# Second layer's projection turned: gated values stationary, output weights moving

### What does this kernel compute?

```python
# attention -> x, 2304 tokens x 512
def _moe_ref(x, w_gate, w_val, w_out):          # first layer, d_ff = 1536
    gate = 1.0 / (1.0 + np.exp(-(x @ w_gate)))
    return (gate * (x @ w_val)) @ w_out
def _moe2_ref(x, w_gate, w_val, w_out):         # second layer
    g = x @ w_gate
    silu = g * (1.0 / (1.0 + np.exp(-g)))
    return (silu * (x @ w_val)) @ w_out         # 2304 x 512
```

### What was edited?

In the steps whose hidden features belong to the second layer (`rowwise`), a slot takes 128 tokens of `h_mat` as weights and moves all 512 columns of `o_mat`, so a pair of steps has six slots of six matmuls with 512 columns where it had eight of six with 384. Each step then has slots 0, 1 and 2 and no slot 3. `y_sum` holds 128 tokens x 512 in each of six chunks, and VectorE adds 128x512 at a time. The output is laid out as tokens x 512. At the end the last chunk is made in two halves of 256 columns, and its second half is stored on ScalarE's queue. The first layer's projection is as it was.

```diff
-END_BANKS = (4, 0, 1, 2, 3, 5, 4, 0)
+END_BANKS = (4, 0, 1, 2, 3)
+LAST_BANKS = (5, 4)
+CHUNKS = PAIR // P
+ROW_HALF = DM // 2
+ROWWISE = FB * PASSES
+def rowwise(E):
+    return E >= ROWWISE
+def y_before(F):
+    return 4 * (F - 2) if F <= ROWWISE + 2 else 4 * ROWWISE + 3 * (F - ROWWISE - 2)
...
+        y_rows = y_sum[:].rearrange("p c t -> p (c t)").rearrange("p (j n) -> p j n", n=DM)
...
+            def store_rows(p, j):
+                first = PAIR * (p - PASSES) + P * j
+                sp.wait_ge(y_added, y_before(FB * (p + 1)) + j + 1)
+                sp.dma_start(out[first:first + P, :], y_rows[:, j, :]).then_inc(row_stored[j], 16)
             def store_last():
-                c, t = DC - 1, PASSES - 1
-                for i in range(2):
-                    sp.wait_ge(y_added, 4 * STEPS - 1 + i)
-                    sp.dma_start(out[c, :, PAIR * t + HALF * i:PAIR * t + HALF * (i + 1)], y_sum[:, c, HALF * i:HALF * (i + 1)]
-                                 ).then_inc(y_stored[c], 16)
+                j, first = CHUNKS - 1, TOKENS - P
+                sp.wait_ge(y_added, y_before(STEPS) + CHUNKS)
+                sp.dma_start(out[first:first + P, 0:ROW_HALF], y_rows[:, j, 0:ROW_HALF]).then_inc(row_stored[j], 16)
...
+            j, first = CHUNKS - 1, TOKENS - P
+            act_e.wait_ge(y_added, y_before(STEPS) + CHUNKS + 1)
+            act_e.dma_start(out[first:first + P, ROW_HALF:], y_rows[:, j, ROW_HALF:]).then_inc(row_stored[j], 16)
...
+            def add_rows(F, slot, bank=None):
+                j, n, p = 3 * (F % 2) + slot, y_before(F) + slot, F // FB
+                src = ps[:, ROT_BANKS[n % 2] if bank is None else bank, :]
+                dst = y_rows[:, j, :]
+                dve.wait_ge(y_done, n + 1)
+                if F % FB // 2 == 1:
+                    if p == PASSES:
+                        for c in range(DM * j // PAIR, (DM * (j + 1) - 1) // PAIR + 1):
+                            dve.wait_ge(y_stored[c], 16 * PASSES)
+                    else:
+                        dve.wait_ge(row_stored[j], 16 * (p - PASSES))
+                    nc.vector.tensor_copy(dst, src).then_inc(y_added, 1)
+                else:
+                    dve.wait_ge(y_added, n - 5)
+                    nc.vector.tensor_tensor(dst, src, dst, ALU.add).then_inc(y_added, 1)
+            def add_last(i):
+                j, n, cols = CHUNKS - 1, y_before(STEPS) + CHUNKS - 1, slice(ROW_HALF * i, ROW_HALF * (i + 1))
+                dst = y_rows[:, j, cols]
+                dve.wait_ge(y_done, n + 1 + i)
+                dve.wait_ge(y_added, n - 5)
+                nc.vector.tensor_tensor(dst, ps[:, LAST_BANKS[i], cols], dst, ALU.add).then_inc(y_added, 1)
+            def add_slot(F, slot):
+                if not rowwise(F - 2):
+                    add_y(F, slot)
+                elif slot < 3:
+                    add_rows(F, slot)
...
                 if f in HI_AT and p < LAST_PASS:
                     split_b(p + 1, HI_AT[f])
-                add_y(F, 2)
+                add_slot(F, 2)
                 dve.wait_ge(sig_done, F + 1)
...
-                add_y(F, 3)
+                add_slot(F, 3)
...
+            def rows_of_y(E, j, bank, start, stop, a=0, b=DM):
+                dst, r = ps[:, bank, a:b], E % RING
+                w = o_mat[:, r].rearrange("p s c n -> p s (c n)")[:, :, a:b]
+                x = h_mat[:, r, :, P * j:P * (j + 1)]
+                nc.tensor.matmul(dst, x[:, 0, :], w[:, 0, :], start=start, stop=False)
+                nc.tensor.matmul(dst, x[:, 0, :], w[:, 1, :], start=False, stop=False)
+                return nc.tensor.matmul(dst, x[:, 1, :], w[:, 0, :], start=False, stop=stop)
             def project(F, slot):
-                if F < 2:
+                E = F - F % 2 - 2
+                if F < 2 or (rowwise(E) and slot == 3):
                     return
-                k, n, E = 4 * (F % 2) + slot, 4 * (F - 2) + slot, F - F % 2 - 2
+                n = y_before(F) + slot
+                k = n - y_before(F - F % 2)
+                part, bank = rows_of_y if rowwise(E) else part_of_y, ROT_BANKS[n % 2]
                 if n < 2:
                     pe.wait_ge(combined, UNITS)
                     pe.wait_ge(pt_ready, 4 * UNITS)
...
-            F, E = STEPS, STEPS - 2
+            E, n = STEPS - 2, y_before(STEPS)
             hidden_ready(E)
-            for k in range(6):
-                if k == 0:
-                    pe.wait_ge(y_added, 4 * (F - 2) - 1)
-                if k == 1:
-                    pe.wait_ge(value_done, 2 * F)
-                if k == 5:
-                    pe.wait_ge(y_added, 4 * (F - 2))
-                part_of_y(E, k, END_BANKS[k], True, False)
+            for j in range(CHUNKS - 1):
+                if j == 0:
+                    pe.wait_ge(y_added, n - 1)
+                if j == 1:
+                    pe.wait_ge(value_done, 2 * STEPS)
+                rows_of_y(E, j, END_BANKS[j], True, False)
             hidden_ready(E + 1)
-            for k in range(6):
-                part_of_y(E + 1, k, END_BANKS[k], False, True).then_inc(y_done, 1)
-            for k in range(6, 2 * DC):
-                pe.wait_ge(y_added, 4 * (F - 2) + k - 5)
-                part_of_y(E, k, END_BANKS[k], True, False)
-                part_of_y(E + 1, k, END_BANKS[k], False, True).then_inc(y_done, 1)
+            for j in range(CHUNKS - 1):
+                rows_of_y(E + 1, j, END_BANKS[j], False, True).then_inc(y_done, 1)
+            for i in range(2):
+                pe.wait_ge(y_added, n + i)
+                cols = ROW_HALF * i, ROW_HALF * (i + 1)
+                rows_of_y(E, CHUNKS - 1, LAST_BANKS[i], True, False, *cols)
+                rows_of_y(E + 1, CHUNKS - 1, LAST_BANKS[i], False, True, *cols).then_inc(y_done, 1)
```

More of the change, by code:

```diff
@@ L232, in build @@
         y_stored = [sem(f"y_stored{c}") for c in range(DC)]
+        row_stored = [sem(f"row_stored{j}") for j in range(CHUNKS)]
+        y_rows = y_sum[:].rearrange("p c t -> p (c t)").rearrange("p (j n) -> p j n", n=DM)
         both = ps[:, SIG_BANK:SIG_BANK + 2, 0:HALF]
@@ L313, in reload_o @@
                 n = nth(F)
-                sp.wait_ge(y_done, 4 * (F - 2))
+                sp.wait_ge(y_done, y_before(F))
                 sp.wait_ge(o_stored[F % RING], 16 * (n // FB + 1) * (FB // RING))
@@ L337, in store_y @@
             def store_y(p, c):
[L339 to L342, removed]
-            def store_last():
-                c, t = DC - 1, PASSES - 1
-                for i in range(2):
-                    sp.wait_ge(y_added, 4 * STEPS - 1 + i)
-                    sp.dma_start(out[c, :, PAIR * t + HALF * i:PAIR * t + HALF * (i + 1)], y_sum[:, c, HALF * i:HALF * (i + 1)]
-                                 ).then_inc(y_stored[c], 16)
+                sp.wait_ge(y_added, y_before(FB * (p + 1)) + 2 * (c + 1))
+                sp.dma_start(act[1, c, :, PAIR * p:PAIR * (p + 1)], y_sum[:, c, :]).then_inc(y_stored[c], 16)
+            def store_rows(p, j):
+                first = PAIR * (p - PASSES) + P * j
+                sp.wait_ge(y_added, y_before(FB * (p + 1)) + j + 1)
+                sp.dma_start(out[first:first + P, :], y_rows[:, j, :]).then_inc(row_stored[j], 16)
+            def store_last():
+                j, first = CHUNKS - 1, TOKENS - P
+                sp.wait_ge(y_added, y_before(STEPS) + CHUNKS)
+                sp.dma_start(out[first:first + P, 0:ROW_HALF], y_rows[:, j, 0:ROW_HALF]).then_inc(row_stored[j], 16)
             sp.dma_start(consts[:], constants).then_inc(const_in, 16)
@@ L391, in _ @@
                     load_a(nth(F + 1) + 2)
[L392 to L395, removed]
+                if 0 < p <= PASSES:
+                    if f in (1, 2):
+                        store_y(p - 1, 2 * f - 1)
+                    if f < 2:
+                        store_y(p - 1, 2 * f)
+                if p > PASSES and f < 3:
+                    store_rows(p - 1, 2 * f)
+                    store_rows(p - 1, 2 * f + 1)
                 if fresh(F):
@@ L401, in _ @@
                     keep_a(F + 1)
-            for c in range(DC - 1):
-                store_y(LAST_PASS, c)
+            for j in range(CHUNKS - 1):
+                store_rows(LAST_PASS, j)
             store_last()
             for c in range(DC):
-                sp.wait_ge(y_stored[c], 16 * (LAYERS * PASSES + (c == DC - 1)))
+                sp.wait_ge(y_stored[c], 16 * PASSES)
+            for j in range(CHUNKS):
+                sp.wait_ge(row_stored[j], 16 * (PASSES + (j == CHUNKS - 1)))
             for i in range(2):
@@ L623, in split_o @@
                 if F >= RING:
-                    act_e.wait_ge(y_done, 4 * (F - 2))
+                    act_e.wait_ge(y_done, y_before(F))
                 if n >= RING:
@@ L822, in add_y @@
                     return
-                k, n = 4 * (F % 2) + slot, 4 * (F - 2) + slot
-                src = ps[:, ROT_BANKS[slot % 2] if bank is None else bank, 0:HALF]
```

(48 more changed lines are left out.)

### What does the profiler show before the change?

One profiled execution on the slowest core, in us unless ns is written; L12 is line 12 of the kernel. 1 busy time (PEld: TensorE's weight loads), 2 busy tenths in 40 slices (PEclk: granted clock), 3 DMA queues, 4 the chain that ended last, 5 costly groups with the idle time before them and its releaser, 6 DMA issues.

```text
span 971.0 us, 16780 instructions
## 1 busy us (share of the span) xinstructions
PE 954.4 (98%) x6206; PEld 918.7 (95%) x6206; DVE 740.5 (76%) x1257; ACT 340.1 (35%) x861; POOL 310.4 (32%) x280
## 2 busy tenths in 40 slices
PE   8999899999999999999999999999999999999998
PEld 5777678999999999999999999999999999999998
DVE  5899967877767677667677788788787887777776
ACT  6798964444212122121122344442221222111111
POOL 4525758998500300003001678885003000000000
PEclk9899999999999999999999999999999999999999
DMA  7466449876796555776555787766965555765552
GB/s 280 155 235 224 159 157 358 329 299 262 300 358 230 195 205 219 283 262 234 196 195 195 263 324 281 291 261 244 347 233 195 203 207 218 269 232 205 195 195 87
DMA packets 44522, 232.60 MB, mean 240 GB/s; under 512 B 4768, under 2 KB 6048, under 8 KB 35232
## 3 DMA queue, kind: packets, MB, share of 16 engines
q1 hardware_dynamic: 44448, 231.63, 64.0%
HBM read 160.83 MB, written 70.78 MB: 239 GB/s over the span
## 4 chain that ended last, share of the span: by engine, by line
PE 88%; POOL 3%; DVE 3%; DMA 2%; issue 2%; ACT 1%; SPq 0%; POOLq 0%; DVEq 0%
PE ps L1106 17%; PE ps L1107 17%; PE ps L1108 17%; PE ps L1115 10%; PE ps L1117 10%; PE ps L1116 10%; PE ps L936 1%; DMA a_kept<-a_mat 1%; PE ps L973 1%; PE ps L930 1%; DMA x_raw<-activations 1%; DVE p_loc L748 1%; POOL x_raw L492 1%; PE ps L1003 1%; PE ps L1036 1%
## 5 line engine op out<-in xcount | busy, mean ns | idle before, releaser
L1106 PE MATMUL ps<-b_mat,a_mat 128*128 128x384 f32 x1008 | 337.7, 335 | 2.4 <-POOL a_mat L457 1.9
L1107 PE MATMUL ps<-b_mat,a_mat 128*128 128x384 f32 x1008 | 336.8, 334 | 0.0
L1108 PE MATMUL ps<-b_mat,a_mat 128*128 128x384 f32 x1008 | 336.8, 334 | 0.0
L694 ACT ACTIVATE ps<-gate 128x768 f32<-128x768 f32 x72 | 58.8, 816 | 400.4 <-DVE gate L875 400.3
L1106 PEld LDWEIGHTS ps<-b_mat,a_mat 128*128 128x128 f32 x1008 | 189.2, 188 | 4.7 <-POOL a_mat L457 2.8
L1115 PE MATMUL ps<-h_mat,o_mat 128*128 128x384 f32 x576 | 192.9, 335 | 0.3 <-DVE h_mat L817 0.2
L1117 PE MATMUL ps<-h_mat,o_mat 128*128 128x384 f32 x576 | 192.4, 334 | 0.0
L1116 PE MATMUL ps<-h_mat,o_mat 128*128 128x384 f32 x576 | 192.4, 334 | 0.0
L1107 PEld LDWEIGHTS ps<-b_mat,a_mat 128*128 128x128 f32 x1008 | 189.2, 188 | 0.0
L1108 PEld LDWEIGHTS ps<-b_mat,a_mat 128*128 128x128 f32 x1008 | 189.2, 188 | 0.0
L833 DVE TENSOR_TENSOR y_sum<-ps,y_sum 128x384 f32<-128x384 f32 x240 | 132.8, 554 | 65.1 <-PE ps L1117 65.1
(11 more groups left out here) (91 smaller groups left out, 1156.1 us busy)
## 6 DMA issues: line engine op xcount, KB each, us to landing
a_mat<-a_kept SPq DMA_DIRECT2D x48, 1792.0 KB, 7.2
a_kept<-a_mat SPq DMA_DIRECT2D x24, 1792.0 KB, 7.6
o_mat<-o_kept SPq DMA_DIRECT2D x48, 512.0 KB, 7.5
a_raw<-in_w_in SPq DMA_DIRECT2D x24, 512.0 KB, 3.8
o_kept<-o_mat SPq DMA_DIRECT2D x24, 512.0 KB, 3.8
qk_in<-in_qk_t SPq DMA_DIRECT2D x16, 576.0 KB, 5.5
x_raw<-activations SPq DMA_DIRECT2D x5, 1536.0 KB, 11.6
o_raw<-in_w_out SPq DMA_DIRECT2D x24, 256.0 KB, 2.9
```

What stands on the lines that cost most here:

```text
L694: nc.scalar.activation(both, gate[:], ACT.Sigmoid).then_inc(sig_done, 1)
L1106: nc.tensor.matmul(dst, w[:, 0, :], x[:, 0, :], start=(c == 0), stop=False)
L1107: nc.tensor.matmul(dst, w[:, 0, :], x[:, 1, :], start=False, stop=False)
L1108: last = nc.tensor.matmul(dst, w[:, 1, :], x[:, 0, :], start=False, stop=(c == 1))
```

### How long did it take before?

| | |
|---|---|
| time, median of 3 runs (lowest to highest) | 970.88 us (969.59 to 972.11) |
| the profiled execution's own time | 972.81 us |
| its span, first to last instruction | 971.0 us |
| granted TensorE clock, mean share of full speed | 0.995 |
| TensorE busy | 954.4 us, 98% |
| VectorE busy | 740.5 us, 76% |
| ScalarE busy | 340.1 us, 35% |
| GpSimd busy | 310.4 us, 32% |
| share of TensorE in the chain that ended last | 88% |
| TensorE idle ahead of the projection's matmuls (L1115) | 0.3 us |

### What happened to the run time?

The kernel now needs 1.1% more time.

The changed kernel takes 982.9 us (median of 4 runs, 981.55 to 983.5), the kernel before in the same comparison 970.74 us (4 runs, 969.59 to 972.11). The ratio is 1.0109 with a 95% interval of 1.0084 to 1.0135: slower by about 1%.

A forecast was written before the change was run, and what follows sets the result against it. TensorE was taken to set the time, its layer-two matmuls following without a gap. 970.9 + 8.5 (stall) - 1.4 (fewer matmuls) - 0.3 (end) = 977.7 us; the forecast said 977.3 us, range 973.5 to 980.5.

The forecast's parts named there:

- The sum of the slack: Slot 0 of even layer-two steps, TensorE waiting for VectorE's low part: 0.52 - 1.04 + 0.16 - 0.14 = -0.50 us.
- 0.52 us of slack: Before the change, the matmul behind the low part starts 0.66 us after it; 0.14 us where the wait just binds.
- 1.04 for the missing slot: Taking out slot 3, six matmuls, brings TensorE's waiting matmul in slot 0 forward by 1.04 us.
- the longer first half: The first half of slot 0, ahead of the waiting matmul, gets longer and gives 0.16 us of slack back.
- the wider addition: VectorE's addition of slot 2 reads 512 columns, so the multiplication starts about 0.61 us after it instead of 0.47, 0.14 later.
- a stall of 0.50 us in each of 17 pairs: TensorE waits for the low part in slot 0 of even layer-two steps, 8.5 us in all.
- the credit of 1.4 us for fewer matmuls: Six fewer matmuls in each of 36 steps, at a fixed 0.013 us each, give 2.9 us; half was taken.
- if it grows with the columns, nothing: Case where the 0.013 us per matmul beyond the column time grows with the columns: fewer matmuls give back nothing.
- the 0.3 us that were forecast: At the kernel's end, the shorter last addition and store may give 0.3 us.
- The time of the missing slot was eaten there, as forecast: At the kernel's end, the same wait for the low part eats what the missing slot frees.

### Why the prediction had the direction and the cause right, and the size wrong

**The main cause is a wait that the change creates on TensorE, 8.4 of the 8.7 us between the two traces.** Slot 0 of each even step of layer two waits for VectorE's low part of the step before. Before, the matmul behind that wait stood 0.66 us behind the end of the low part; without slot 3 TensorE reaches it earlier, and it stalls, 0.51 us in a pair read from start to start. Moving slot 0 behind P5, on both engines, and nothing else took a pair of steps from 23.43 to 22.92 us (22.88 before the change), the second layer's steps from 398.90 to 390.54 us and the time to 972.27 us, where the kernel before has 972.81 us on that chip and the changed one 981.59 us. Shortening VectorE's chain instead, by multiplying before slot 2 is added, gave 973.9 us. Two remedies at different ends of the same wait, on two engines, each bring the time back.

**The sum of the slack was right.** The prediction took 0.52 us of slack, took away 1.04 for the missing slot, gave 0.16 back for the longer first half and took 0.14 for the wider addition: a stall of 0.50 us in each of 17 pairs, 8.5 us. Measured: 0.51 us in a pair from start to start, 8.36 us in all. The count is off by one, and luck hides it: the first of the 17 has no stall, since the step ahead of it still has its slot 3, while two others stall longer, by 0.57 and 0.83 us (666.23 to 666.91 and 642.46 to 643.42 in the timeline after, each with the 0.11 us behind it). The single terms hold: six wide matmuls take 1.39 us, so the half is 0.70 instead of 0.52; the multiplication starts 0.60 us after the addition (896.20 to 896.80), where 0.61 was estimated.

**The step that failed is the credit of 1.4 us for fewer matmuls**, half of the 2.9 us that a fixed price of 0.013 us in each would have given back. Nothing came back. 384 columns take 0.173 us from start to start, 512 take 0.232 (1.39 / 6), and 384 to 512 alone would make 0.231. With slot 0 moved, so with the wait gone, a pair of steps took 22.92 us against 22.88 before: not shorter but 0.04 us longer. The prediction named this case ("if it grows with the columns, nothing") and then split the difference without a row that bore on it.

The end gave the 0.3 us that were forecast, only in part for the reason given: from the last multiplication by the sigmoid to the end of the span 12.96 us became 12.60. The last addition gives 0.14 of this (256 columns, 0.42 us, instead of 384, 0.56). The rest comes from TensorE, which has fewer columns left behind the last low part (10752 instead of 11520, by the price above 0.35 us). The time of the missing slot was eaten there, as forecast, but mostly by another wait: TensorE stands 0.68 us for VectorE's last value (967.80 to 968.71, where 0.23 is usual). From the end of the last addition to the end of the span it is 2.44 us before (968.56 to 971.0) and 2.58 after (977.12 to 979.7), so no gain of ScalarE's queue is to be seen; the store alone wasn't tried.

The sum of the prediction's terms was 977.7 us, and the 977.3 us that it forecast lie 0.4 below that with no reason given. With the wait at 8.4 us and all the rest behind the second multiplication at 0.1 (403.04 us to the end of the span before, 403.15 with the wait gone), it would have been 979.4 us from 970.9, within its range of 973.5 to 980.5. The first medians stand 12.2 us apart (970.74 and 982.9 us), the second pair 8.8 us (972.81 and 981.59 us), and the two traces 8.7 us. So the credit explains 1.4 us of the 5.6 between forecast and first median, and some 3.5 us are left over beyond the mechanism. The likely source is scatter of the part ahead of layer two, which came 3.4 us earlier in one execution of the changed kernel than in another; no trace of a slower execution shows it, and its cause stays open. The range was drawn about the mechanism alone and left too little for scatter.

### What carries over to other kernels?

A slot of independent work between the producer's last input and the consumer's wait is slack, whatever else it was for; when a change merges slots, add up again, from start to start, what stands between the two on each engine, and see which wait binds after it. When the slack is gone, look first at order: here 0.5 us a pair came back by putting the waiting slot six matmuls later, or by letting VectorE take the operation on the chain before one that nobody waits for. Fewer and wider matmuls save nothing by themselves unless a row shows that the price per matmul is fixed.

### What did the runs show of the hardware that was not expected?

The price of a matmul from start to start, at the full clock in this kernel, went almost with its columns. From the end of the changed kernel's timeline of TensorE (start, duration, engine, line, operation, tiles):

```profile
975.08 0.28 PE L1191 MATMUL ps<-o_mat,h_mat 128*128 128x256 f32 x1
...
976.27 0.28 PE L1192 MATMUL ps<-o_mat,h_mat 128*128 128x256 f32 x1
```

Ten matmuls of 256 columns take 1.19 us, 0.119 each; 384 columns take 0.173 (before, twelve from 899.13 to 901.21) and 512 take 0.232, which is 0.465, 0.451 and 0.453 ns a column. From 256 to 384 columns something is saved per column, from 384 to 512 nothing.

The Trainium skill, in the page "TensorE: Matmul & The Clock Gate", section "Back-to-back issue gap", gives N / 2.4 + 2.5 ns as the gap of an isolated matmul on a warm array, an estimate of 162.5 ns at 384 columns and 215.8 at 512, and about 131 ns at 512 for a sustained stream of weight loads and matmuls. This kernel is such a stream, and its 173.3 and 231.7 ns lie above all of these; they differ by 58 ns where the formula has 53. The measurement decides. The Trainium skill, in the page "Perfetto Trace Analysis", section "Matmuls", says that larger matmuls are more efficient when they are possible; between 384 and 512 columns no run here shows it.

A wait costs more than the gap: it also costs the overlap of the weight load. In the changed kernel, with `h_mat` as weights, the load of the waiting matmul started with the matmul itself, at 901.25, and the next start came 0.34 us later instead of 0.23: 0.11 of the 0.51 us of the stall. This doesn't come from `h_mat` being the weights. In one of the few pairs where the same wait binds before the change, with `h_mat` as the operand that moves, the load starts with the matmul too (PEld is the weight load), and the next start comes at 595.88, 0.28 us later instead of 0.17:

```profile
595.60 0.44 PE L1115 MATMUL ps<-h_mat,o_mat 128*128 128x384 f32 x1
595.60 0.19 PEld L1115 LDWEIGHTS ps<-h_mat,o_mat 128*128 128x128 f32 x1 [0.36 <-DVE h_mat L817]
```
